# First output weights loaded early, staged weights loaded in parts, and smaller GpSimd pieces in the second function

### What is the reference?

```python
def reference(q, k, v, moe_w_a, moe_w_b, moe_w_out, moe2_w_in, moe2_w_out, moe2_a, moe2_b):
    # attention inside chunks of 64 tokens: q, k, v are (4, 8, 576, 64)
    attn = softmax(q_c @ k_c.T / sqrt(64))
    x = (attn @ v_c), as 2304 tokens x 512
    # first function: d_ff = 1536
    x = ((x @ w_a) * (x @ w_b)) @ w_out
    # second function: d_ff = 2048
    h = x @ w_in
    P = a[0] + a[1] * h + a[2] * h**2 + a[3] * h**3
    Q = 1.0 + abs(b[0]) * abs(h) + abs(b[1]) * h**2
    return (P / (Q + 1e-6)) @ w_out
```

### What was edited?

The raw output weights of quad 0 are loaded into the staging part, and those of quad 1 into a part of the slot `T_ODD`, instead of both into their slots in `w`; quad 0's load is issued right behind the load of quad 2's weights, and the rounding and the remainders of both stand ahead of those of quad 2. The load of a staged quad's weights waits for one part of the staging area at a time. In the second function GpSimd makes the remainders of `w_in`, `w_out` and of two tiles of x in pieces, and `first2(0)` waits for each of its two banks on its own.

```diff
--- before.py
+++ after.py
@@ -242,6 +242,13 @@
                 return stage[:, start:stop]
             return w32[:, w_slot(n), LO, start:stop]
 
+        def raw_wo(n):
+            if n == 0:
+                return stage[:, WO:SLOT]
+            if n == 1:
+                return w32[:, T_ODD, LO, 2 * TILE:2 * TILE + D]
+            return raw_w(n, WO, SLOT)
+
         W_CUTS = ((A11, S3), (S3, S1), (S1, WO))
 
         def f_of(n):
@@ -337,14 +344,16 @@
                     dst = dst.rearrange("p (c f) -> p c f", c=DC)
                 sp.dma_start(dst, src).then_inc(raw1_loaded[i], 16)
 
-            def load_ab(n):
+            def load_ab(n, freed=False):
                 cols = slice(f_of(n) * P, (f_of(n) + 1) * P)
-                for wt, at in ((w_a, A11), (w_b, S3)):
+                for i, (wt, at) in enumerate(((w_a, A11), (w_b, S3))):
+                    if freed:
+                        sp.wait_ge(ws_ready, 3 * (n - 2) + i + 1)
                     sp.dma_start(raw_w(n, at, at + 2 * HALF).rearrange("p (c f) -> p c f", c=DC),
                                  wt[:, cols].rearrange("(c p) f -> p c f", p=P)).then_inc(ab_loaded[n % 2], 16)
 
             def load_wo(n):
-                sp.dma_start(raw_w(n, WO, SLOT), w_out1[f_of(n) * P:(f_of(n) + 1) * P, :]).then_inc(wo_loaded[n % 2], 16)
+                sp.dma_start(raw_wo(n), w_out1[f_of(n) * P:(f_of(n) + 1) * P, :]).then_inc(wo_loaded[n % 2], 16)
 
             def load_w2(fp, i):
                 dst = w2_at(w32, fp, LO, i)
@@ -383,24 +392,23 @@
 
             sp.wait_ge(av_done, UNITS)
             load_ab(2)
+            load_wo(0)
             for blk in range(BLOCKS):
                 if blk > 0:
                     sp.wait_ge(p3_done, 2 * blk)
                     load_ab(2 * blk + 1)
                     sp.wait_ge(sum_done1, DC * 2 * blk)
                 else:
-                    sp.wait_ge(out_done, G1)
-                    load_wo(0)
+                    sp.wait_ge(ab_done, SPG1)
                 load_wo(2 * blk + 1)
+                if blk == 0:
+                    sp.wait_ge(wo_ready, 1)
+                    load_wo(2)
                 if 2 * blk + 4 < QUADS:
-                    sp.wait_ge(ws_ready, 3 * (2 * blk + 3))
-                    load_ab(2 * blk + 4)
+                    load_ab(2 * blk + 4, freed=True)
                 if 0 < blk < BLOCKS - 1:
                     sp.wait_ge(wo_ready, 2 * blk + 1)
                     load_wo(2 * blk + 2)
-                if blk == 0:
-                    sp.wait_ge(wo_hi_done, 1)
-                    load_wo(2)
                 if blk == 2 * BPP:
                     sp.wait_ge(p3_done, 2 * QPP)
                     for i in range(PPF2):
@@ -445,6 +453,8 @@
             def sums(n):
 
                 pool.wait_ge(ab_loaded[n % 2], 32 * (n // 2 + 1))
+                if in_stage(n) and n > 2:
+                    pool.wait_ge(ws_ready, 3 * (n - 1))
                 half = lambda at: raw_w(n, at, at + HALF)
                 nc.gpsimd.tensor_tensor(half(S1), half(S3), half(A22), ALU.add).then_inc(s1_done, 1)
                 pool.wait_ge(s1_done, order_of_sums(n) + 1)
@@ -466,14 +476,17 @@
             def rest_wo(n):
                 pool.wait_ge(wo_hi_done, n + 1)
                 for start, stop in ((WO, WO + HALF), (WO + HALF, SLOT)):
-                    last = nc.gpsimd.tensor_tensor(w[:, w_slot(n), LO, start:stop], raw_w(n, start, stop),
+                    last = nc.gpsimd.tensor_tensor(w[:, w_slot(n), LO, start:stop], raw_wo(n)[:, start - WO:stop - WO],
                                                    w[:, w_slot(n), HI, start:stop], ALU.subtract)
                 last.then_inc(wo_ready, 1)
 
             def rest_w2(fp, i):
                 pool.wait_ge(w2_hi_done, PPF2 * fp + i + 1)
-                nc.gpsimd.tensor_tensor(w2_at(w, fp, LO, i), w2_at(w32, fp, LO, i), w2_at(w, fp, HI, i),
-                                        ALU.subtract).then_inc(w2_ready, 1)
+                lo, raw, hi = w2_at(w, fp, LO, i), w2_at(w32, fp, LO, i), w2_at(w, fp, HI, i)
+                for at in range(0, PW, HALF):
+                    last = nc.gpsimd.tensor_tensor(lo[:, at:at + HALF], raw[:, at:at + HALF], hi[:, at:at + HALF],
+                                                   ALU.subtract)
+                last.then_inc(w2_ready, 1)
 
             for i in range(FIRSTS):
                 rest_first(i)
@@ -486,10 +499,14 @@
                 if blk > 0:
                     sums(2 * blk + 1)
                     rest_ws(2 * blk + 1)
+                else:
+                    rest_wo(0)
+                    rest_wo(1)
                 if blk < BLOCKS - 1:
                     rest_ws(2 * blk + 2)
-                rest_wo(2 * blk)
-                rest_wo(2 * blk + 1)
+                if blk > 0:
+                    rest_wo(2 * blk)
+                    rest_wo(2 * blk + 1)
                 if 2 * blk + 4 < QUADS:
                     sums(2 * blk + 4)
                 if blk > 2 * BPP:
@@ -499,8 +516,10 @@
             for t in (TILES - 2, TILES - 1):
                 pool.wait_ge(x2_hi_done, t + 1)
                 tok = slice(t * TILE, (t + 1) * TILE)
-                nc.gpsimd.tensor_tensor(x_lo[:, :, tok], y[:, t, :].rearrange("p (c n) -> p c n", c=DC),
-                                        x_hi[:, :, tok], ALU.subtract).then_inc(x2_ready, 1)
+                for c in range(DC):
+                    last = nc.gpsimd.tensor_tensor(x_lo[:, c, tok], y[:, t, c * TILE:(c + 1) * TILE],
+                                                   x_hi[:, c, tok], ALU.subtract)
+                last.then_inc(x2_ready, 1)
             for fp in range(2, FPAIRS2):
                 for i in range(PPF2):
                     rest_w2(fp, i)
@@ -791,16 +810,16 @@
                 fp = 2 * g + m % SPT2
                 if m % SPG2 < SPT2:
                     pe.wait_ge(w2_ready, PPF2 * fp + 2)
-                if m == 0:
-                    pe.wait_ge(prod1_done, QUADS)
-                elif m == 1:
+                if m == 1:
                     pe.wait_ge(prod2_done, QUADS)
-                else:
+                elif m > 1:
                     pe.wait_ge(h_used, m - 1)
                 if g == 0 and m % SPT2 == 0:
                     pe.wait_ge(x2_ready, t + 1)
                 tok = slice(t * TILE, (t + 1) * TILE)
                 for e in range(2):
+                    if m == 0:
+                        pe.wait_ge(prod1_done, QUADS - 1 + e)
                     last = product3(hidden(m)[:, e, :], [(w_pair(slot2(fp), c * HALF + e * P), both(x_hi, x_lo, c, tok))
                                                          for c in range(DC)])
                 last.then_inc(h_done, 1)
@@ -978,7 +997,7 @@
                     act.wait_ge(out_done, G1)
                 else:
                     act.wait_ge(sum_done1, DC * 2 * (n // 2))
-                nc.scalar.copy(w[:, w_slot(n), HI, WO:SLOT], raw_w(n, WO, SLOT)).then_inc(wo_hi_done, 1)
+                nc.scalar.copy(w[:, w_slot(n), HI, WO:SLOT], raw_wo(n)).then_inc(wo_hi_done, 1)
 
             def round_w2(fp, i):
                 n = PPF2 * fp + i
@@ -1131,6 +1150,9 @@
                     round_g(n - 1, 1)
                 copy_p7(n)
                 copy_u2(n)
+                if blk == 0:
+                    round_wo(0)
+                    round_wo(1)
                 if blk > 0:
                     round_w(n + 1, 0)
                 pair, part = blk // BPP + 1, blk % BPP
@@ -1157,7 +1179,6 @@
                     round_w(n + 2, 1)
                     copy_u2(n + 1)
                     round_w(n + 2, 2)
-                    round_wo(n)
                 else:
                     if blk < BLOCKS - 1:
                         for i in range(3):
@@ -1167,7 +1188,7 @@
                     round_wo(n)
                     copy_p7(n + 1)
                     copy_u2(n + 1)
-                round_wo(n + 1)
+                    round_wo(n + 1)
             for i in range(PPF2 - 1):
                 round_w2(1, i)
             round_g(QUADS - 1, 0)
```

### What did one profiled run look like?

How to read it: one execution, slowest core, us unless ns; L and a number is a source line. 1 busy time by engine, 2 the same in 40 slices (tenths; PEclk the granted TensorE clock), 3 DMA queues, 4 the chain that set the end, 5 groups by cost and what they waited for, 6 DMA issues and landing times.

```text
span 886.0 us, 14842 instructions
## 1 busy us (share of the span) xinstructions
PE 875.7 (99%) x5848; PEld 828.9 (94%) x5848; DVE 676.1 (76%) x887; ACT 503.7 (57%) x769; POOL 381.4 (43%) x444
## 2 busy tenths in 40 slices
PE   8999999999999999999999999999999999999998
PEld 7899999999999999999999998999999999999996
DVE  5677865666666666665565989998999899988887
ACT  5656654444444444454444787786676676665662
POOL 0330244989899999979993033200111011100000
PEclk9999999999999999999999999999999999999999
DMA  9985201222222222242211300002000200000002
GB/s 189 216 188 114 62 26 54 66 58 62 72 72 72 72 72 67 66 119 72 72 48 49 101 7 1 1 14 82 1 1 1 95 1 1 0 1 36 37 36 108
DMA packets 104262, 53.40 MB, mean 60 GB/s; under 512 B 58880, under 2 KB 95744, under 8 KB 104192
## 3 DMA queue, kind: packets, MB, share of 16 engines
q1 hardware_dynamic: 104192, 52.45, 22.3%
HBM read 47.71 MB, written 4.72 MB: 59 GB/s over the span
## 4 chain that ended last, share of the span: by engine, by line
PE 80%; POOL 9%; DVE 4%; ACT 3%; DMA 2%; issue 2%; SPq 0%; DVEq 0%; ACTq 0%; POOLq 0%
PE ps L606 33%; PE ps L833 20%; PE ps L657 17%; POOL w L462 6%; PE ps L524 3%; DMA w<-in_moe_w_b 1%; DVE tmp L1499 1%; DMA tmp<-in_moe_w_b 1%; PE ps L587 1%; PE ps L594 1%; PE ps L595 1%; PE ps L599 1%; PE ps L753 1%; PE ps L561 1%; PE ps L757 1%
## 5 line engine op out<-in xcount | busy, mean ns | idle before, releaser
L606 PE MATMUL ps<-x_hi,w 128*128 128x384 f32 x864 | 230.6, 336 | 0.7 <-DVE tmp L1518 0.3
L833 PE MATMUL ps<-w,g_hi 128*128 128x512 f32 x576 | 177.6, 391 | 0.0
L606 PEld LDWEIGHTS ps<-x_hi,w 128*128 128x128 f32 x864 | 157.0, 188 | 3.2 <-DVE tmp L1518 0.7
L475 POOL TENSOR_TENSOR w<-w 128x512 fp32r<-128x512 f32 x32 | 47.5, 1491 | 231.4 <-ACT w L986 231.4
L606 PE MATMUL ps<-x_lo,w 128*128 128x384 f32 x432 | 144.7, 335 | 0.0
L657 PE MATMUL ps<-x_hi,w 128*128 128x384 f32 x480 | 133.9, 334 | 0.0
L606 PE MATMUL ps<-g_hi,w 128*128 128x384 f32 x480 | 127.0, 335 | 2.4 <-POOL w L469 2.3
L833 PEld LDWEIGHTS ps<-w,g_hi 128*128 128x128 f32 x576 | 107.4, 188 | 21.0 <-ACT g_hi L1223 0.4
L833 PE MATMUL ps<-w,g_lo 128*128 128x512 f32 x288 | 112.1, 392 | 0.0
L462 POOL TENSOR_TENSOR w<-w 128x256 fp32r<-128x256 f32 x112 | 87.5, 816 | 50.9 <-ACT w L973 49.8
L1376 DVE TENSOR_TENSOR y<-y,ps 128x384 f32<-128x384 f32 x120 | 64.2, 550 | 54.1 <-PE ps L606 54.0
(11 more groups left out here) (125 smaller groups left out, 1640.6 us busy)
## 6 DMA issues: line engine op xcount, KB each, us to landing
w<-in_moe_w_out SPq DMA_DIRECT2D x32, 256.0 KB, 3.2
out<-y SPq DMA_DIRECT2D x18, 256.0 KB, 2.0
y<-in_q SPq DMA_DIRECT2D x16, 256.0 KB, 4.4
y<-in_k SPq DMA_DIRECT2D x16, 256.0 KB, 4.7
y<-in_v SPq DMA_DIRECT2D x16, 256.0 KB, 5.0
w<-in_moe_w_a SPq DMA_DIRECT2D x16, 256.0 KB, 4.1
w<-in_moe_w_b SPq DMA_DIRECT2D x16, 256.0 KB, 4.5
w<-in_moe_w_in SPq DMA_DIRECT2D x16, 256.0 KB, 4.1
```

What stands on the lines that cost most here:

```text
L475: nc.gpsimd.tensor_tensor(w2_at(w, fp, LO, i), w2_at(w32, fp, LO, i), w2_at(w, fp, HI, i), ALU.subtract).then_inc(w2_ready, 1)
L606: last = nc.tensor.matmul(dst, left, right, start=n == 0, stop=n == 3 * len(pairs) - 1)
L833: last = nc.tensor.matmul(out_bank(n), left[:, 2 * (m % 2) + e, u * P:(u + 1) * P], w[:, slot2(fp), right, DC * HALF + e * D:DC * HALF + ( ...
```

### How fast was the old version?

| | before |
|---|---|
| median of 3 runs | 887.55 us |
| lowest, highest | 885.63, 887.62 us |
| the profiled execution's own time | 887.79 us |
| its span in the profile | 886.0 us |
| TensorE (PE) busy | 875.7 us (99%) |
| VectorE (DVE) busy | 676.1 us (76%) |
| ScalarE (ACT) busy | 503.7 us (57%) |
| GpSimd (POOL) busy | 381.4 us (43%) |

### What did the forecast say?

The prediction took TensorE to set the time throughout, busy 875.7 of 886.0 us. It summed 1.4 + 1.2 + 0.6 + 0.3 to 0.6 as about 3.3 us off 887.55, giving 884.3 us, range 882.9 to 887.0.

### Faster or slower?

Change in run time: -0.54%.

The changed kernel took 881.92 us (median of 4 runs, 881.54 to 882.25). Beside it the kernel before took 886.69 us in 4 runs, and 886.28 us in the 19 runs that stood beside the first experiments. The ratio is 0.9946, 95% interval 0.9929 to 0.9964: 4.8 us faster.

What follows compares the result with a forecast made beforehand.

Steps and rivals of the forecast that it cites:

- The mechanism for the first function: First function: TensorE's wait for output weights' remainders goes, GpSimd runs ahead, later waits shrink or vanish; about 3.2 us.
- the sum: Both functions: 1.4 + 1.2 + 0.6 + 0.3 to 0.6, written as about 3.3 us off 887.55 us.
- its last term: Final entry of the addition, 0.3 to 0.6 us, beyond the 3.2 us of the first function's four windows.
- the windows with missing matmuls: First function, 5 us stretches from 150, 245, 220 and 200 us: about 1.4, 1.2, 0.3 and 0.3 us lost.
- the 3 us: First function: output weights' remainders moved into GpSimd's idle time let it start quad 4's sums some 3 us sooner.
- strongest case for the other side: Splits of quad 2 delayed or VectorE's additions slowed; waits only move, TensorE loses 1 us more, 888.5 us; no separate chance.
- the stretch near 470 us: A stretch TensorE loses time in, listed with the first function's windows; perhaps 0.3 us more to win.
- the finer wait of first2(0): Start of the second function: it meets no recorded wait; no gain of its own was given.
- GpSimd's pieces: Second function: smaller pieces may let VectorE in sooner; TensorE's only recorded wait from 500 to 550 us is 0.3 us.
- Its own terms, 1.4 + 1.2 + 0.6 + 0.3 to 0.6: Stretches from 150 us, from 245 us, from 220 and 200 us together, then the last entry; written as about 3.3 us.

Runs made afterwards that it cites:

- the first experiments: Four parts, each alone on the kernel before: early output weights 885.32 us, staged load in parts 884.45, split wait of first2(0) 885.99, GpSimd pieces 885.16.

### Why was the prediction right on the direction and wrong on the size?

**The main cause.** TensorE waited in the first function for GpSimd's remainders of the output weights, at the matmuls that apply them (`second_sum`) of blocks 0, 2, 3 and 4, and in the trace of the kernel before these waits cost it 1.44, 0.36, 0.36 and 1.36 us, 3.52 of the 4.58 us that the change wins behind the attention part. They have two causes, and the change removes both. In block 0 the remainders stood behind those of quad 2: with everything else of the change in place and only this undone, the kernel took 883.58 us instead of 881.92, and one wait of 1.43 us came back. In the blocks behind it GpSimd had no lead, since each block it waited for a staged load (the raw weights of an even quad, into `tmp`) that was issued only when it had finished the last remainder from that area. With only the load in parts added to the kernel before, the three later waits were gone and the time was 884.45 us against 886.28. All three traces with the load in parts are free of waits in blocks 1 to 4, and all five without it lose 0.76 to 2.58 us there. In the whole change GpSimd's waiting for staged loads fell from 10.8 to 0.9 us, and the chain that ended last went from 80% to 97% TensorE.

**Which step failed.** The mechanism for the first function was right; the sum was too small, and it was taken off too high a start. The prediction took 3.3 us off 887.55 us. The traces show 4.58 us: 3.52 us where the sum had 3.2, and 1.06 us where its last term had 0.3 to 0.6, the term that was most wrong. Another 0.2 to 0.5 us was lost in adding the terms up. The start was 0.9 us above the 886.69 us measured beside the changed kernel. All of these errors point the same way.

**Right: that the windows with missing matmuls give the size.** The prediction counted 22, 23, 29 and 29 matmuls where 30 or 31 fit and made 3.2 us of them. Matmul by matmul it was 3.52 us. There is some luck in it, since that trace is the longest of three with the same first function: the other two lose 2.80 and 2.68 us against the changed kernel.

**Right: that GpSimd would run ahead; the 3 us were put down to one part and need both.** The prediction said that the output weights' remainders, once out of the way, let GpSimd start the sums of quad 4 some 3 us sooner, and named the load in parts as a further gain. With the early output weights alone it started them 1.1 us sooner, in a run whose quads began 1.4 us sooner, because it then waited 5.50 us for the staged load instead of 1.72 us. That kernel lost nothing in block 0, lost 1.8 us in block 1, and took 885.32 us against 886.28, ratio 0.9991 (0.9981 to 1.0001), not clear of no change. Counted from the start of the first quad, the sums of quad 4 start at 22.8 us before, 23.1 us with the early output weights alone, 21.0 us with the load in parts alone and 18.5 us with the whole change, 4.3 us sooner. The prediction's strongest case for the other side was that waits only move. A wait did stand in another block with the early output weights alone, but one stood there also in one of the traces with the first function as before; in the whole change none is left.

**Wrong: the last term, for the stretch near 470 us and the second function.** The sum gave it 0.3 to 0.6 us, with "the finer wait of first2(0) meets no recorded wait". It was 1.06 us, in two terms:

- The finer wait won 0.49 us. There was a recorded wait, 0.25 us put down to "issue" at 474.47 us, and the time from the start of the last quad's last matmul to the next start was 0.59 us where 0.18 is usual. With the finer wait alone added to the kernel before it was 0.18 us. The prediction had seen that a stretch near 470 us held few matmuls, gave it 0.3 us and took it for the same kind as the others. Its own count would have given the size, three matmuls of 0.16 us:

```profile
470.00:475.00 5.00, 4.75 (x28) 4.46 (x27) 2.19 (x5) 3.34 (x7) 4.35 (x5) 1.00 0.29 97
```

- GpSimd's pieces won 0.57 us near 537 us, where 0.3 us of waiting was recorded; the prediction took the recorded time for the most that could be won. Two VectorE operations beside GpSimd's large pieces took 2.88 and 2.04 us, and 1.35 and 1.77 us beside the small ones; with the pieces alone changed the wait was gone. That the two engines hinder each other agrees with the Trainium skill, page "Advanced Engine Details and Errata", section "GPSIMD Details": GpSimd shares a read and a write interface with VectorE and conflicts with VectorE's operations that have two SBUF inputs, as these have.

**Wrong: the addition.** Its own terms, 1.4 + 1.2 + 0.6 + 0.3 to 0.6, make 3.5 to 3.8 us and not the 3.3 us that it wrote down.

**Wrong: where it started from.** It took off from the median of three runs, 887.55 us, two of which were high. With 19 runs the kernel before is at 886.28 us, between 884.77 and 888.27. From 886.69 us, the median beside the changed kernel, and with the 4.6 us found in the traces, the time comes out at 882.1 us; 881.92 was measured. The range ended at 882.9 us, since it let the gain be hardly larger than the sum.

**What stays open.** Undoing the load in parts cost 1.5 us by the medians and 0.8 us in the traces, undoing the early output weights 1.7 us and 1.5 us; the intervals of the two kernels' ratios (0.9957 to 0.9982 and 0.9959 to 0.9982) and that of the change (0.9929 to 0.9964) overlap, so the shares are known to about 1 us only. Whether the two parts together win more than their sum is not shown: alone they won 1.0 and 1.8 us by the medians, and undoing them cost 1.7 and 1.5 us. Without the load in parts the waits also change place from run to run: with the first function unchanged the one of over 1 us stood once in block 4, once in block 1 and once in block 3. The same staged load held GpSimd up 5.50 us in one run and 3.98 us in another. That the load in parts also steadies the time fits this, but too few runs were made to show it.

### What carries over to other kernels?

When an off-path engine delivers just in time in many blocks, look for the loop that keeps it from gaining a lead: here remainder, free the staging area, load, sum. Here work taken out of its way was turned into waiting at the load of that loop (1.72 us became 5.50 us), and the later waits of TensorE went only in the kernels that issued the load earlier. A part that alone is not clear of no change can still be worth having: taking the early output weights out of the whole change cost 1.7 us. To size short waits of TensorE, use the time from start to start, or count matmuls per window: the recorded idle time was 0.25 us for 0.49, 0.3 for 0.57 and 1.2 for 1.44. And where the forecast gain is half a per cent, a median of three runs, which was 1.3 us off the median of 19 here, can be as large an error as all those of the sum together (3.3 us forecast, 4.58 us in the traces).

### What did the runs show of the hardware?

In this kernel cutting a GpSimd subtraction made it dearer for GpSimd and the VectorE operations beside it shorter. The second tile of x, 128 x 1536, took GpSimd 3.51 us in one operation; the timeline after shows four of 128 x 384:

```profile
521.57 5.37 POOL L520 TENSOR_TENSOR x_lo<-y,x_hi 128x384 fp32r<-128x384 f32 x4 [10.99 <-ACT x_hi L1139]
```

Together they take 5.37 us. The remainders of the second function's weights went from 32 operations and 47.5 us busy to 64 and 69.2 us. GpSimd has idle time there and in the changed kernel TensorE has no recorded wait from 130 to 560 us, so this costs nothing here.

A VectorE operation with two SBUF inputs was held up to the end of a GpSimd operation. It took 1.0 us elsewhere, and 3.15 and 2.88 us where it started 1.4 us after a GpSimd subtraction of 3.78 and 3.51 us; both times it ended 0.8 us behind the end of that subtraction.

The landing of a load varied more than was expected. The wait for one and the same staged load, behind the same GpSimd operation, was 5.50 us in one run and 3.98 us in another, and the attention part ended up to 1.6 us apart in kernels that do not differ in it.
